# A tile's attention in two places between GEMM steps in place of three

## The chip, the core and the metric

The kernel runs on one core of a Trainium2 chip: TensorE (PE) for matrix products, VectorE (DVE), ScalarE (ACT) and GpSimd (POOL) for elementwise work, SyncE (SP) and DMA queues for transfers. The metric is the device time in microseconds (us), the median of several runs.

## What is computed

Three layers after one another, all in float32: a linear attention with a decaying state, a dense feed-forward layer with a clipped-square activation, and a mixture of experts with one expert for each token.

```python
B, H, S, D = 4, 8, 768, 48
for t in range(S):                                   # attention, per batch and head
    y[:, :, t] = einsum('bhd,bhde->bhe', r_t, state + (u * k_t) v_t)
    state = w * state + k_t v_t
h = x @ w_in                                         # 3072 x 384 by 384 x 2048
g = where(h >= 1, h, where(h <= -1, 0, (h + 1)**2 / 4))
x = g @ w_out                                        # 2048 x 384
logits = normed(x) @ normed(expert_emb).T / tau      # 8 experts, top one is taken
out = gate * (relu(x @ w1[e]) @ w2[e])
```

## The kernel before

The change lies in `stage_ab`, which does attention, the dense layer and the logits together, about 31 to 538 us of the profiled execution; the experts (`stage_rc`) follow.

**Tiles.** 3072 tokens are 24 tiles of 128 (`it`; batch `it % 4`, position `it // 4`). Attention is done by tile in chunked form: r and k are scaled by powers of the decay (`scale_r`, `scale_k`, VectorE), transposed by PE (`turn_rk`, four matmuls each), copied to SBUF by ScalarE (`turned_rk`), multiplied into a 128x128 matrix for each head (`scores`), masked by VectorE's predicated copy over a diagonal written before (`causal`), and then used by `make_y` (state part, v part), while `update` multiplies k and v into the new state. `next_state` on VectorE adds this to the old state and scales it by the decay. ScalarE's `rows_y` and VectorE's `rows_low` split y into two float32r halves, the GEMM's moving operand `x0T`.

**The GEMM.** Four tiles are one chunk `c` of 512 tokens, six chunks in all. While PE works on chunk `c` of the dense layer, it does the attention of chunk `c + 1`. A chunk is 16 steps `f`, each a slice of 128 of the 2048 inner columns: the up GEMM of nine 128x512 matmuls into `h_ps[f % 2]` (L935), then, on some steps, attention work, then the down GEMM `down(c, f - 2)`, nine matmuls into `x_ps` (L917). Between up and down lie the elementwise operations of the activation: clamp (VectorE L723), the part above one and the square (ScalarE L499, L500), their sum (VectorE L732) and a split into halves (ScalarE L505, VectorE L710). Each tile has four steps: transposes on `f % 4 == 0`, scores on 1, update and output on 2, nothing on 3. The tiles 0 to 3 are done before the first GEMM; tiles 20 to 23 need no update, as no tile follows in their batch.

**Order.** Each engine's program is one list, written out by hand in these loops; engines meet only at semaphores. `wait(eng, name, step, n)` waits until an event of that step has been counted. PE's list is in order, so a wait stops all that stands behind it; weight loads (PEld) may run ahead of the matmul before them.

**Banks.** PSUM has eight banks: `h_ps` 2, `x_ps` 3, `a_ps` 2 and `l_ps` 1. From tile 4 on a tile's transposes of r and k, its two halves of the scores, the update (in `a_ps[0]`) and y (in `a_ps[1]`) all use `a_ps`. `l_ps` holds the logits of the chunk before (`make_logits` on step 7, `turn_logits` on step 8, VectorE's `logits_out` after it) and once the turned embedding (`emb_turn`, chunk 0, step 14).

## Times and profile before

| | |
|---|---|
| median of 3 runs | 771.16 us (770.61 to 772.4) |
| profiled execution, its own time | 772.4 us |
| its span, first to last instruction | 770.3 us |
| busy: PE, weight loads, VectorE, ScalarE, GpSimd | 94%, 79%, 55%, 40%, 15% |
| L917 and L935, matmuls by high and low weights | 1728 matmuls, about 590 us busy |

Times in the rows are microseconds from the start of the span, durations us in the timeline. A PE matmul's end is modelled: a 128x512 one has a duration of 0.39 us though the next starts 0.23 us after it, and the small ones last 0.27 us. So starts are read, and the start of the last one of a group is the group's end less 0.27 us. PEld are weight loads. In the timeline neighbouring instructions of one kind are one row with their count; in brackets stands the idle time before the row and what ended it.

### The profile page before, as it was taken

The numbers are of one execution on the slowest core, as the hardware profiler recorded it, in microseconds if no ns is written. First come the engines' busy times: TensorE is split into PE (matmuls) and PEld (weight loads), VectorE is DVE, ScalarE is ACT, GpSimd is POOL, SyncE is SP. The second block draws the span as 40 slices with busy tenths as digits, with TensorE's granted clock in tenths as the row PEclk, the third lists the DMA queues.
The fourth block names the chain that finished last, engine by engine and source line by source line (L and its number), as shares of the span: only waits on it lengthen the run. The fifth ranks groups of instructions, "written<-read, shape, count | busy, mean of one in ns | idle before, by whom it ended". The sixth has DMA issues, their size and how long they took to land. (4 is left out here: it accounts for less than half of the span.)

```text
span 770.3 us, 12804 instructions
## 1 busy us (share of the span) xinstructions
PE 727.2 (94%) x4947; PEld 611.1 (79%) x4948; DVE 423.3 (55%) x687; ACT 311.0 (40%) x545; POOL 119.1 (15%) x149
## 2 busy tenths in 40 slices
PE   5899999999999999999999999998099999999995
PEld 4678888878888888888887888886089999998995
DVE  6778787756667566756666554543543222223321
ACT  3467665444454345444453445444232212122120
POOL 6200022222211222222122100000420000000000
PEclk9999999999999999999999999999589999999998
DMA  8793112111120112111010001001530220202011
GB/s 151 203 220 76 32 32 63 31 31 31 33 68 16 31 32 63 32 31 31 11 42 3 1 1 42 1 0 42 164 127 1 83 82 2 83 1 82 15 66 41
DMA packets 88316, 40.36 MB, mean 52 GB/s; under 512 B 77112, under 2 KB 84928, under 8 KB 88256
## 3 DMA queue, kind: packets, MB, share of 16 engines
q1 hardware_dynamic: 86400, 34.61, 18.0%
q10 hardware_dynamic: 1856, 4.93, 1.7%
q8 instruction: 39, 0.64, 0.4%
q14 instruction: 21, 0.17, 0.1%
HBM read 30.10 MB, written 9.44 MB: 51 GB/s over the span
## 5 line engine op out<-in xcount | busy, mean ns | idle before, releaser
L917 PE MATMUL x_ps<-g_p,wout_hi 128*128 128x512 f32 x576 | 185.5, 403 | 0.2
L935 PE MATMUL h_ps<-x0T,win_hi 128*128 128x512 f32 x576 | 179.2, 393 | 1.9 <-DVE x0T L638 1.9
L499 ACT ACTIVATE above<-h_ps,minus_one 128x512 f32<-128x512 f32 x96 | 65.9, 687 | 180.1 <-DVE mid L723 179.6
L935 PEld LDWEIGHTS h_ps<-x0T,win_hi 128*128 128x128 f32 x576 | 108.0, 189 | 25.2 <-DVE x0T L638 2.2
L917 PEld LDWEIGHTS x_ps<-g_p,wout_hi 128*128 128x128 f32 x576 | 103.1, 188 | 26.7 <-issue 4.4
L723 DVE TENSOR_SCALAR mid<-h_ps 128x512 f32<-128x512 f32 x96 | 66.2, 690 | 99.8 <-PE h_ps L935 99.6
L1472 PE MATMUL ch_ps<-x_p,w_p 128*128 128x512 f32 x432 | 109.1, 400 | 12.2 <-DVE w_p L1538 12.2
L935 PE MATMUL h_ps<-x0T,win_lo 128*128 128x512 f32 x288 | 112.9, 392 | 0.0
L917 PE MATMUL x_ps<-g_p,wout_lo 128*128 128x512 f32 x288 | 112.6, 391 | 0.0
L732 DVE TENSOR_TENSOR mid<-mid,above 128x512 f32<-128x512 f32 x96 | 75.5, 787 | 65.4 <-ACT mid L500 65.4
L1461 PE MATMUL cy_ps<-w_p,h_p 128*128 128x384 f32 x576 | 107.7, 336 | 0.0
L1461 PEld LDWEIGHTS cy_ps<-w_p,h_p 128*128 128x128 f32 x576 | 102.0, 188 | 3.8 <-issue 0.2
L1472 PEld LDWEIGHTS ch_ps<-x_p,w_p 128*128 128x128 f32 x432 | 82.3, 192 | 28.6 <-issue 13.0
L1550 DVE SCALAR_TENSOR_TENSOR h_p<-ch_ps,h_p 128x512 fp32r<-128x512 f32 x48 | 33.2, 691 | 123.0 <-ACT h_p L1418 123.0
L1418 ACT ACTIVATE h_p<-ch_ps 128x512 fp32r<-128x512 f32 x48 | 28.7, 597 | 158.8 <-PE ch_ps L1472 158.8
L505 ACT ACTIVATE g_p<-mid 128x512 fp32r<-128x512 f32 x96 | 60.7, 632 | 69.4 <-DVE mid L732 69.4
L710 DVE TENSOR_TENSOR g_p<-mid,g_p 128x512 fp32r<-128x512 f32 x96 | 81.8, 852 | 0.7 <-ACT g_p L505 0.7
L388 POOL TENSOR_TENSOR sc_m<-ident,q 128x1024 f32<-128x1024 f32 x17 | 32.3, 1897 | 264.5 <-DVE q L608 264.5
L500 ACT ACTIVATE mid<-mid,half_col 128x512 f32<-128x512 f32 x96 | 68.4, 712 | 0.0
L917 PEld LDWEIGHTS x_ps<-g_p,wout_lo 128*128 128x128 f32 x288 | 54.1, 188 | 12.1
L935 PEld LDWEIGHTS h_ps<-x0T,win_lo 128*128 128x128 f32 x288 | 54.4, 189 | 11.6
L259 POOL TENSOR_TENSOR ruk<-rkv,u_rep 128x384 f32<-128x384 f32 x17 | 24.0, 1412 | 32.3 <-DVE q L608 30.3
(212 smaller groups left out, 628.5 us busy)
## 6 DMA issues: line engine op xcount, KB each, us to landing
xr<-xT_scratch SPq DMA_DIRECT2D x8, 768.0 KB, 4.8
rkv<-in_v SPq DMA_DIRECT2D x24, 192.0 KB, 2.9
xT_scratch<-xbuf ACTq DMA_DIRECT2D x6, 768.0 KB, 4.0
out<-acc SPq DMA_DIRECT2D x12, 384.0 KB, 2.4
rkv<-in_r SPq DMA_DIRECT2D x20, 192.0 KB, 2.9
rkv<-in_k SPq DMA_DIRECT2D x20, 192.0 KB, 3.6
win_raw<-in_moe_w_in SPq DMA_DIRECT2D x48, 64.0 KB, 3.8
wout_raw<-in_moe_w_out SPq DMA_DIRECT2D x4, 768.0 KB, 7.1
```

The costliest lines, as they stand in the source:

```text
L388: raises(pool.tensor_tensor(tile_set(it).sc_m[:, :, :], ident[:, :].rearrange("p (o t) -> p o t", o=1).broadcast_to([P, H, P]), q[:, it % ...
L499: raises(act.activation(above[:, f % 2], h_ps[f % 2][:, :], ACT.Relu, bias=minus_one[:, :]), "over")
L500: raises(act.activation(mid[:, at % NM], mid[:, at % NM], ACT.Square, bias=half_col[:, :], scale=0.5), "squared")
L505: raises(act.activation(g_p[:, at % NG, 0], mid[:, at % NM], ACT.Copy), "g_hi")
L710: raises(dve.tensor_tensor(g_p[:, at % NG, 1], mid[:, at % NM], g_p[:, at % NG, 0].bitcast(FP32), ALU.subtract), "g_lo")
L723: raises(dve.tensor_scalar(mid[:, at % NM], h_ps[f % 2][:, :], -1.0, 1.0, ALU.max, ALU.min), "clamped")
L732: raises(dve.tensor_tensor(mid[:, at % NM], mid[:, at % NM], above[:, f % 2], ALU.add), "g_sum")
L917: last = pe.matmul(x_ps[kk][:, :], (wout_hi, wout_lo)[a][:, f, cols], g_p[:, at % NG, b], start=(f == 0 and n == 0), stop=(f == NF1 - 1 an ...
L935: last = pe.matmul(h_ps[f % 2][:, :], (win_hi, win_lo)[a][:, f // QF, kk, cols], x0T[:, c % 2, b, kk], start=(kk == 0 and n == 0), stop=(k ...
L1461: last = pe.matmul(y_ps[t][:, 0:HD], h_p[:, f % NH, a, t * P:(t + 1) * P], w2_p[:, b, f], start=(f == 0 and n == 0), stop=(f == NF2 - 1 an ...
L1472: last = pe.matmul(h_ps[f % 2][:, :], w1_p[:, a, kk, f * P:(f + 1) * P], x_p[:, par, b, kk], start=(kk == 0 and n == 0), stop=(kk == KD - ...
L1550: raises(dve.scalar_tensor_tensor(h_p[:, f % NH, 1], h_ps[f % 2][:, :], 0.0, h_p[:, f % NH, 0].bitcast(FP32), ALU.max, ALU.subtract), "h_lo")
```

## The change

The transposes of tile `it + 1` move from step 0 of its own four to step 2 of tile `it`, behind the output. The update moves from step 2 to step 1, behind the scores; it no longer waits for the masked scores. For this the transposed k and the update go to `l_ps` in place of `a_ps[1]` and `a_ps[0]`, and waits order them against the logits and the embedding that use this bank (`logits_through`; `make_logits`, `emb_turn`). The first transposes (tile 4) stay on step 0 of chunk 0. VectorE adds the state (`sum_state`) and scales r and k of the next tile on step 1, behind `causal`, in place of step 3. ScalarE copies the transposed tiles at the end of step 2, behind `rows_y`. `emb_turn` moves from step 14 to 15. The number of matmuls, copies and transfers stays the same.

```diff
--- before.py
+++ after.py
@@ -242,6 +242,18 @@
 
         def tile_set(it):
             return first[it] if it < B else set_a
+
+        def turn_banks(it):
+
+            return tile_set(it).banks if it < B else (a_ps[0], l_ps)
+
+        def state_bank(it):
+
+            return tile_set(it).banks[0] if it < B else l_ps
+
+        def logits_through(eng, it, slot):
+
+            wait(eng, "l_out", it // B - (2 if it % B >= slot else 3))
 
         LAST = NTILE - B
         DIAG_ACT = (0, 1, 2, 4, 5, 6, 7)
@@ -425,7 +437,7 @@
                         wait(act, "y_done", it - 1)
                     for j, dst in enumerate((a.rT, a.kT)):
                         wait(act, "tr_done", it, j + 1)
-                        raises(act.activation(dst[:, :], a.banks[j][:, :], ACT.Copy), "tr_sb")
+                        raises(act.activation(dst[:, :], turn_banks(it)[j][:, :], ACT.Copy), "tr_sb")
 
                 def rows_y(it):
 
@@ -492,17 +504,19 @@
                     for f in range(NF1):
                         it = (c + 1) * B + f // 4
                         at = c * NF1 + f
-                        if attn and f % 4 == 3:
-                            rows_y(it)
                         wait(act, "clamped", c, f + 1)
                         wait(act, "g_sum", c, f - 1)
                         raises(act.activation(above[:, f % 2], h_ps[f % 2][:, :], ACT.Relu, bias=minus_one[:, :]), "over")
                         raises(act.activation(mid[:, at % NM], mid[:, at % NM], ACT.Square, bias=half_col[:, :], scale=0.5), "squared")
-                        if attn and f % 4 == 0:
+                        if c == 0 and f == 0:
                             turned_rk(it)
                         wait(act, "g_sum", c, f + 1)
                         wait(act, "g_used", c, f + 1 - NG)
                         raises(act.activation(g_p[:, at % NG, 0], mid[:, at % NM], ACT.Copy), "g_hi")
+                        if attn and f % 4 == 2:
+                            rows_y(it)
+                            if it + 1 < NTILE:
+                                turned_rk(it + 1)
                         if c == 0 and f % 2 == 1 and f < NF1 - 1:
                             split_wout(f // 2 + 1)
                             if f < NF1 - 3:
@@ -625,11 +639,13 @@
                         wait(dve, "u_done", it)
                         raises(dve.tensor_tensor(state[:, b], a.banks[0][:, 0:HD], step, ALU.mult), "stated")
                         return
-                    wait(dve, "u_done", it)
-                    raises(dve.tensor_tensor(sum_t[:, :], a.banks[0][:, 0:HD], state[:, b], ALU.add), "summed")
                     wait(dve, "summed", it - B)
                     wait(dve, "y_done", it)
                     raises(dve.tensor_tensor(state[:, b], sum_t[:, :], step, ALU.mult), "stated")
+
+                def sum_state(it):
+                    wait(dve, "u_done", it)
+                    raises(dve.tensor_tensor(sum_t[:, :], state_bank(it)[:, 0:HD], state[:, it % B], ALU.add), "summed")
 
                 def rows_low(it):
                     c, b, a = it // B, it % B, tile_set(it)
@@ -716,9 +732,9 @@
                         it = (c + 1) * B + f // 4
                         at = c * NF1 + f
                         if attn and f % 4 == 3:
+                            rows_low(it)
                             if it < LAST:
                                 next_state(it)
-                            rows_low(it)
                         wait(dve, "h_done", c, f + 1)
                         raises(dve.tensor_scalar(mid[:, at % NM], h_ps[f % 2][:, :], -1.0, 1.0, ALU.max, ALU.min), "clamped")
                         if f:
@@ -732,11 +748,14 @@
                         raises(dve.tensor_tensor(mid[:, at % NM], mid[:, at % NM], above[:, f % 2], ALU.add), "g_sum")
                         if attn and f % 4 == 1:
                             causal(it)
+                            if it < LAST:
+                                sum_state(it)
+                            if it + 1 < NTILE:
+                                scale_r(it + 1)
+                                scale_k(it + 1)
                         if c == 0 and f == 0:
                             own_sum(B)
                         if attn and f % 4 == 3 and it + 1 < NTILE:
-                            scale_r(it + 1)
-                            scale_k(it + 1)
                             if it + 1 in OWN_DVE:
                                 own_weight(it + 1)
                             own_sum(it + 1)
@@ -772,18 +791,21 @@
                         wait(pe, "scaled", it - B)
                     if it == B:
                         wait(pe, "stated", 1)
-                        wait(pe, "x_lo", 1)
+                        wait(pe, "x_lo", 3)
                     elif it > B:
-                        wait(pe, "stated", min(it, LAST) - 1)
-                        wait(pe, "x_lo", it - 1)
+                        wait(pe, "masked", it - 1)
+                        wait(pe, "summed", min(it, LAST) - 1 - B)
+                        logits_through(pe, it - 1, 2)
                     for j, src in enumerate((a.rs, a.ks)):
                         for pr in range(NPAIR):
-                            last = pe.transpose(a.banks[j][:, pr * P:(pr + 1) * P], flat(src[:, 2 * pr:2 * pr + 2]), ident[:, :])
+                            last = pe.transpose(turn_banks(it)[j][:, pr * P:(pr + 1) * P], flat(src[:, 2 * pr:2 * pr + 2]), ident[:, :])
                         raises(last, "tr_done")
 
                 def scores(it):
                     a = tile_set(it)
                     wait(pe, "tr_sb", it)
+                    if it >= B:
+                        wait(pe, "x_lo", it - 1)
                     for pr in range(NPAIR):
                         cols = slice(pr * P, (pr + 1) * P)
                         for odd in range(2):
@@ -795,12 +817,16 @@
                 def update(it):
                     v, a = rkv[:, it % B, 2], tile_set(it)
                     v_here(pe, it)
-                    wait(pe, "masked", it)
                     if it < B:
+                        wait(pe, "masked", it)
                         wait(pe, "k_scaled", it)
+                    else:
+                        logits_through(pe, it, 2)
+                        if it == 2 * B:
+                            pe.wait_ge(e_step, 2 + NORM_STEPS + 6)
                     for pr in range(NPAIR):
                         cols = slice(pr * 2 * D, (pr + 1) * 2 * D)
-                        last = pe.matmul(a.banks[0][:, cols], flat(a.ks[:, 2 * pr:2 * pr + 2]), flat(v)[:, cols],
+                        last = pe.matmul(state_bank(it)[:, cols], flat(a.ks[:, 2 * pr:2 * pr + 2]), flat(v)[:, cols],
                                          start=True, stop=True)
                     raises(last, "u_done")
 
@@ -847,6 +873,8 @@
                         return l_ps[t * GROUP:(t + 1) * GROUP, 0:P]
 
                     wait(pe, "l_out", c - 1)
+                    if c < NC - 2:
+                        wait(pe, "tr_sb", (c + 2) * B + 2)
                     for kk in range(KD):
                         wait(pe, "x_out", c, kk + 1)
                         for t in range(TPC):
@@ -898,6 +926,7 @@
 
                 def emb_turn():
                     pe.wait_ge(e_step, 2 + NORM_STEPS + 4)
+                    wait(pe, "tr_sb", 2 * B)
                     for kk in range(KD):
                         pe.transpose(l_ps[:, kk * E:(kk + 1) * E], e_sb[:, kk * P:(kk + 1) * P], ident[0:E, 0:E])
                     pe.matmul(l_ps[0:1, KD * E:KD * E + KD], ones[:, 0:1], in_range[:, :], start=True, stop=True).then_inc(e_turned, 1)
@@ -940,15 +969,17 @@
                             update(3)
                         if attn:
                             it = (c + 1) * B + f // 4
-                            if f % 4 == 0:
+                            if c == 0 and f == 0:
                                 turn_rk(it)
                             if f % 4 == 1:
                                 scores(it)
-                            if f % 4 == 2:
                                 if it < LAST:
                                     update(it)
+                            if f % 4 == 2:
                                 make_y(it)
-                        if c == 0 and f == 14:
+                                if it + 1 < NTILE:
+                                    turn_rk(it + 1)
+                        if c == 0 and f == 15:
                             emb_turn()
                         if c and f == L_SLOT:
                             make_logits(c - 1)
```

## Rows read from the trace of the kernel before

**Rows 1.** Waits of PE: line, releaser, us in total, times, longest.
```profile
PE a_ps L803 <- DVE sc_m L616: 1.5, 1, 1.5
```

**Rows 2.** Timeline of PE (start, duration, instruction), each step's first row.
```profile
266.60 0.62 PE L935 MATMUL h_ps<-x0T,win_hi 128*128 128x512 f32 x2
...
270.69 0.61 PE L935 MATMUL h_ps<-x0T,win_hi 128*128 128x512 f32 x2
...
275.71 0.63 PE L935 MATMUL h_ps<-x0T,win_hi 128*128 128x512 f32 x2
...
281.12 0.62 PE L935 MATMUL h_ps<-x0T,win_hi 128*128 128x512 f32 x2
...
287.99 0.63 PE L935 MATMUL h_ps<-x0T,win_hi 128*128 128x512 f32 x2
```

**Rows 3.** Timeline of PE, 283 to 286 us: update, output, down GEMM.
```profile
283.16 1.03 PE L803 MATMUL a_ps<-rkv,ks 128*128 128x96 f32 x8
284.12 0.65 PE L825 MATMUL a_ps<-rT,state 128*32 128x128 f32 x16
...
285.24 0.62 PE L838 MATMUL a_ps<-sc_m,vz 128*32 128x128 f32 x16
285.79 0.74 PE L917 MATMUL x_ps<-g_p,wout_hi 128*128 128x512 f32 x2
```

**Rows 4.** Timeline of PE, chunk 4, step 2 (output alone) and step 3: first rows.
```profile
389.32 0.62 PE L935 MATMUL h_ps<-x0T,win_hi 128*128 128x512 f32 x2
...
395.30 0.62 PE L935 MATMUL h_ps<-x0T,win_hi 128*128 128x512 f32 x2
```

**Rows 5.** Timeline of PE, 277 to 279 us: scores and the down GEMM.
```profile
277.85 1.16 PE L791 MATMUL a_ps<-rT,kT 48*128 48x128 f32 x16
278.94 0.73 PE L917 MATMUL x_ps<-g_p,wout_hi 128*128 128x512 f32 x2
```

**Rows 6.** Timeline of VectorE, PE and its weight loads, chunk 0, step 6.
```profile
64.44 1.36 DVE L616 COPY_PREDICATED sc_m<-mask,a_ps 128x512 f32<-128x512 int32 x2
...
65.52 0.39 PE L935 MATMUL h_ps<-x0T,win_lo 128*128 128x512 f32 x1
...
65.91 0.97 PEld L803 LDWEIGHTS a_ps<-rkv,ks 128*128 128x128 f32 x8 [0.43 <-issue]
65.94 1.10 PE L803 MATMUL a_ps<-rkv,ks 128*128 128x96 f32 x8
```

**Rows 7.** Timeline of PE and its weight loads, chunk 0, step 0: update, then transposes.
```profile
35.76 0.83 PE L803 MATMUL x_ps<-rkv,ks 128*128 128x96 f32 x6
...
36.32 0.47 PEld L781 LDWEIGHTS a_ps<-ident,rs 128*128 128x128 f32 x4
```

**Rows 8.** Timeline of PE and its weight loads, 17.7 to 18.8 us: transposes of tile 3.
```profile
17.68 0.42 PEld L781 LDWEIGHTS x_ps<-ident,rs 128*128 128x128 f32 x4 [0.26 <-DVE tab_k L685]
...
18.18 0.60 PE L781 MATMUL l_ps<-ident,ks 128*128 128x128 f32 x4
```

**Rows 9.** Timeline of POOL, PE and VectorE, chunk 0, steps 0 to 3.
```profile
34.56 0.24 POOL L380 COPY vz<-rkv 128x64 f32<-128x64 f32 x1 [5.06 <-DMA rkv<-in_v]
...
40.55 0.73 PE L935 MATMUL h_ps<-x0T,win_hi 128*128 128x512 f32 x2
...
42.88 1.33 DVE L616 COPY_PREDICATED sc_m<-mask,a_ps 128x512 f32<-128x512 int32 x2
...
49.24 0.61 PE L935 MATMUL h_ps<-x0T,win_hi 128*128 128x512 f32 x2
```

**Rows 10.** Timeline of PE, POOL and VectorE, chunk 1, steps 4 and 5.
```profile
142.11 1.90 POOL L388 TENSOR_TENSOR sc_m<-ident,q 128x1024 f32<-128x1024 f32 x1 [16.28 <-DVE q L608]
142.58 1.98 DVE L710 TENSOR_TENSOR g_p<-mid,g_p 128x512 fp32r<-128x512 f32 x1
...
144.74 0.62 PE L935 MATMUL h_ps<-x0T,win_hi 128*128 128x512 f32 x2
...
149.98 1.35 DVE L616 COPY_PREDICATED sc_m<-mask,a_ps 128x512 f32<-128x512 int32 x2
```

## The prediction

> **What bounds the kernel now.** I read the page first: the matrix engine (PE) is busy 94% of the span and everything else at most 55%, so the time is PE's own order of work plus its holes. Next the waits of PE: inside the stage that the change touches they hold one hole of note, 1.5 us in front of an update [rows 1]. Then the timeline of PE, where the unit is the step: one "up" GEMM of nine 128x512 matmuls (L935), a place for attention work, one "down" GEMM of nine (L917). A step starts where its first L935 matmul starts. A bare step takes 270.69 - 266.60 = 4.09 us, with eight transposes in its place 5.02, with the scores 5.41, with update and output 6.87 [rows 2]. The chunks of tiles 8 to 19 repeat this to 0.03 us outside the steps that carry the logits. So VectorE and ScalarE decide nothing as long as their results come before PE asks, and a tile's attention costs 0.93 + 1.32 + 2.78 = 5.03 us of PE time.
>
> **What a place costs beyond its work.** Where the shape of the matmuls changes, the next one waits until the array is empty. In the update-and-output place the last of eight update matmuls starts at 283.16 + 1.03 - 0.275 = 283.91 and the first 32-column one at 284.12; the last output matmul starts at 285.24 + 0.62 - 0.27 = 285.59 and the down GEMM at 285.79: 0.20 us each [rows 3]. From transposes or update, which have the GEMM's 128-column shape, no such gap shows. I count the gaps of a tile. Now: GEMM to scores, scores to GEMM, update to output, output to GEMM: four. After: GEMM to scores, scores to update, GEMM to output, output to transposes: four as well. A merged place therefore saves less than "one place fewer" suggests, and I cost each merge by itself.
>
> **1. The update moves behind the scores** (tiles 4 to 19, 16 times). Now it costs the difference between a step with update and output, 6.87 [rows 2], and one with output alone, 395.30 - 389.32 = 5.98 [rows 4]: 0.89 us. Behind the scores it starts on an emptied array. The scores run holds PE from 277.85 to 278.94 [rows 5] whatever follows. A fresh update is in the trace: weights at 65.91, last matmul at 65.94 + 1.10 - 0.275 = 66.765 [rows 6], so 0.86 us, if the next weight load follows at once. That is what an update followed by transposes shows: last matmul at 35.76 + 0.83 - 0.275 = 36.315, next load at 36.32 [rows 7]. Gain 0.03 us, 16 times: **0.45 us**. The trace never shows an update followed by a GEMM. Bounds: 0 (as with transposes) to +0.20 (as with the output), and I take 0, since shape and width are those of the transposes. No gain below 0 is open, the loads being 0.11 apart already.
>
> **2. The transposes of the next tile move behind the output** (tiles 5 to 23, 19 times). Alone they cost 0.93 [rows 2]. On an emptied array they ran from 17.68 to the start of the last one at 18.18 + 0.60 - 0.27 = 18.51 [rows 8]: 0.83 us. The gap after the output is paid by today's output place too, and the return to the GEMM is the one paid today. Gain 0.10 us, 19 times: **1.9 us**. No row has an output followed by transposes. Bounds: 0.05 gained (0.88, if the first starts 0.05 late) and 0.23 (if the whole restart and one gap went).
>
> Here a rule speaks against the change. The Trainium skill, TensorEngine Tiling (Array Packing), section Key Properties, says that changing the tiling mode drains the engine while changing the tile within a mode does not. The trace agrees as far as it goes: 0.20 us at 283.91 and 285.59, none at 36.32. By the rule alone, with four changes of mode before and after, both merges would gain nothing; that is the second rival below.
>
> **3. The holes of the first chunk.** In step 2 of chunk 0 the update waits for the causal copy of tile 4, which ends at 42.88 + 1.33 = 44.21, and the step takes 49.24 - 40.55 = 8.69 instead of 6.87, so 1.82 are lost [rows 9]. After the change this update runs a step earlier and needs no causal copy, only v of tile 4, which POOL was already reading at 34.56 [rows 9]. It fills 0.99 us (0.86 plus the return). Step 2 then starts at 41.5, PE comes to the output at 43.7, and the output, which does need the copy, waits until 44.3: 0.65 lost. Gain 1.82 - 0.65 = **1.17 us**. The transposes of tile 5 behind it want its scaled k: copy to 44.21, then three VectorE operations of 0.55, 44.8, 45.3, 45.8; the output ends at 46.0. So 0.2 us of slack. In step 6 the update began at 65.94 in place of 65.52 + 0.23, for the same reason (copy 64.44 + 1.36 = 65.80) [rows 6]; that hole of **0.2 us** closes, as the copy is then asked for 0.9 us later.
>
> **4. Other edits, at nothing.** ScalarE's copies of the transposed tiles move behind its copy of y; scores want them three GEMM halves later, over 3 us of cover. VectorE's sum of the state, scaling of r and k move from the fourth step of a tile to the second; the scaling of k is what the next transposes now wait for (below). Loads: r, k and v are wanted up to two steps earlier, and SyncE issues them three tiles ahead; if a load came late, PE's whole queue behind the transposes would stand. The logits matmuls wait for the copy out of their bank; ScalarE makes it about 5 us after the up GEMM of step 6 ends (an estimate: five elementwise operations of 0.7 and three copies of 0.5), and PE asks 2.7 + 2.05 + 2.05 = 6.8 after it. The embedding's small matmuls, which shared the place of step 14, get step 15's to themselves: one more departure from the GEMM and return to it, 0.2 us at most, against a small wait of today's step 14 that goes; I take 0.
>
> **The sum** is 0.45 + 1.9 + 1.17 + 0.2 = 3.7 us. On the profiled execution: span 770.3 - 3.7 = 766.6, its time 772.4 - 3.7 = 768.7. The median of the runs, 771.16, lies 1.2 under that execution, so 767.4.
>
> **Rivals.**
> - *The GEMM after the update starts on an emptied array.* For: it does after every other kind of attention matmul but the transposes [rows 3]. Against: rows 7. 16 x 0.20 = 3.2 back: 770.6. Chance 0.10.
> - *Four changes of shape stay four, merging gains nothing.* Only the holes of chunk 0 close: 771.16 - 1.4 = 769.8. Against it speak the 0.93 and 0.83 of transposes in their two surroundings. Chance 0.15.
> - *More is saved:* each merged pair of transposes saves 0.23, so 19 x 0.13 = 2.5 more: 764.9. Chance 0.08.
> - *Slower: the transposes wait for the scaled k in every tile.* Now VectorE scales k in a tile's fourth step; after, right behind the causal copy of the second, and PE's queue stands until it is done. Where it is tightest in the second chunk, the up GEMM of step 5 starts at 144.74 and the copy at 149.98, to 151.33; with 1.65 for three more operations the scaling ends 8.2 us after the GEMM's start, and about 9.1 if VectorE keeps its clock time while PE comes 0.93 earlier. PE asks at 2.05 + 2.2 + 2.05 + 2.05 + 1.75 = 10.1. So 1.0 us of slack. It goes if VectorE is slowed: beside POOL's 1.90 us diagonal at 142.11 its 0.68 us subtraction took 1.98 [rows 10]. Were POOL's work to slide by a step onto the queue behind the copy, four operations would lose some 0.9 each, 3.6 in all, 2.6 beyond the slack. I price it at 0.5 us a tile: 19 x 0.5 = 9.5 lost against the forecast, 776.9. It decides from 0.28 us a tile on, where 19 x 0.28 = 5.3 us eat the gain and another 1.5. Against: POOL starts when q is summed, which comes 0.9 earlier after the change, away from the copy. Chance 0.07.
> - *In chunk 0 the slacks of 0.2 to 0.8 us are not there* and the wait only moves from the update to the transposes: 1 to 2 us of the sum go, 768.4 to 769.4. Chance 0.08.
>
> **How the numbers follow.** The forecast has 0.52. About 0.2% (1.5 us) is what a measurement of this kernel can tell from no change, so faster means under 769.6: the forecast, the larger saving, most of the last rival and a third of the second, 0.72 together. Same: the first, the rest of the second and of the last, 0.21. Slower: 0.07. The range takes the larger saving at its lower end and the first two rivals at its upper, with 0.1% of spread: 764.8 to 770.9.
>
> **What would show it.** Right: scores-and-update steps of 4.09 + 1.32 + 0.86 = 6.27 us, output-and-transposes steps of 5.98 + 0.83 = 6.81, two bare steps of 4.09, so a tile's four steps at 21.26 in place of 21.39. A scores-and-update step of 6.5 is the first rival. An output-and-transposes step of 6.9 or more with no wait is the second, and with a wait for VectorE's scaled k (L583 now) before the transposes the slower one. In chunk 0, step 2 should lose 0.65 us before the output. I am wrong altogether if PE shows waits in chunks 1 to 4.

## Result and profile after

| | before | after |
|---|---|---|
| median of the runs | 771.91 us (16 runs, 769.50 to 773.39) | 768.64 us (16 runs, 767.26 to 770.80) |
| ratio to before, with its 95% interval | | 0.9960 [0.9951, 0.9969] |
| profiled execution, span | 770.3 us | 765.2 us |
| profiled execution, its own time | 772.4 us | 767.3 us |
| from step 1 of chunk 0 to the start of chunk 5 | 424.98 us | 421.92 us |

The change is faster by 0.40%, 3.3 us; the forecast was 3.7 us. The last line of the table is the stretch in which all attention between GEMM steps lies but the first transposes, those of tile 4; it is taken from the first up-GEMM matmul of either end, and it is the measure for everything below (called *the stretch*). It shortened by 3.06 us.

The spans differ by 5.1 us, 2 us more than that. Of these, 1.6 lie in step 0 of chunk 0, where TensorE's clock was granted at half its 2.4 GHz for 3.4 us in the profile of before and not at all in that of after; the busy time by stretch shows it in the column PEclk (the first fence is before, the second after). The same half-speed piece of 3.4 us came back in a second profile of the unchanged new kernel. It comes and goes with either kernel, and I leave step 0 out of all sums.

```profile
31.00:37.40 6.40, 6.40 (x34) 5.63 (x35) 3.20 (x7) 2.42 (x4) 0.41 (x2) 0.73 0.84 188
```

```profile
30.80:35.60 4.80, 4.80 (x34) 4.42 (x34) 3.19 (x7) 2.32 (x4) 0.41 (x2) 1.00 0.78 144
```

**Steps.** In the timeline of PE after, each step's first row in chunk 3 answers to [rows 2]:

```profile
288.95 0.62 PE L964 MATMUL h_ps<-x0T,win_hi 128*128 128x512 f32 x2
...
293.03 0.62 PE L964 MATMUL h_ps<-x0T,win_hi 128*128 128x512 f32 x2
...
299.34 0.62 PE L964 MATMUL h_ps<-x0T,win_hi 128*128 128x512 f32 x2
...
306.13 0.62 PE L964 MATMUL h_ps<-x0T,win_hi 128*128 128x512 f32 x2
...
310.21 0.62 PE L964 MATMUL h_ps<-x0T,win_hi 128*128 128x512 f32 x2
```

These are 4.08, 6.31, 6.79 and 4.08 us: a bare step, scores with update, output with transposes, a bare step. Forecast were 4.09, 6.27, 6.81, 4.09. A tile takes 21.26 us, as forecast, where it took 21.39 by the same rows.

**Inside the two places** (timeline of PE after, answering to [rows 3, 5]). The last update matmul starts at 296.26 + 1.13 - 0.275 = 297.12 and the GEMM at 297.17: a gap of 0.05, not 0.20. The last output matmul starts at 302.59 + 0.62 - 0.27 = 302.94 and the first transpose at 303.14, 0.20 later, just as the GEMM used to. Both figures run from start to start, so they hold the last matmul's own time; what that changes is told in the part on the 0.10 below.

```profile
295.17 1.16 PE L813 MATMUL a_ps<-rT,kT 48*128 48x128 f32 x16
296.26 1.13 PE L829 MATMUL l_ps<-rkv,ks 128*128 128x96 f32 x8
297.17 0.70 PE L946 MATMUL x_ps<-g_p,wout_hi 128*128 128x512 f32 x2
...
302.59 0.62 PE L864 MATMUL a_ps<-sc_m,vz 128*32 128x128 f32 x16
303.14 0.66 PE L801 MATMUL a_ps<-ident,rs 128*128 128x128 f32 x4
303.63 0.60 PE L801 MATMUL l_ps<-ident,ks 128*128 128x128 f32 x4
303.99 0.71 PE L946 MATMUL x_ps<-g_p,wout_hi 128*128 128x512 f32 x2
304.54 0.39 PE L946 MATMUL x_ps<-g_p,wout_lo 128*128 128x512 f32 x1
```

**Waits.** In the stretch the waits of PE after have this one line in place of [rows 1]; no transposes wait for the scaled k anywhere:

```profile
PE a_ps L851 <- DVE sc_m L630: 0.7, 1, 0.7
```

### The profile page after: what moved, and what is told of

It reads as the page before. It is cut to its first block and busy times, and to the rows that moved or that the text cites. A ratio compares the mean times of both kernels' runs of the same rounds, so it can differ in the third digit from the quotient of the medians.

```text
span 765.2 us, 12834 instructions
## 1 busy us (share of the span) xinstructions
PE 722.6 (94%) x4947; PEld 607.1 (79%) x4948; DVE 407.1 (53%) x687; ACT 311.4 (41%) x545; POOL 118.6 (16%) x149
## 5 line engine op out<-in xcount | busy, mean ns | idle before, releaser
L946 PE MATMUL x_ps<-g_p,wout_hi 128*128 128x512 f32 x576 | 182.5, 398 | 0.2 <-DVE g_p L726 0.2
L748 DVE TENSOR_TENSOR mid<-mid,above 128x512 f32<-128x512 f32 x96 | 70.8, 738 | 70.8 <-ACT mid L510 70.7
L726 DVE TENSOR_TENSOR g_p<-mid,g_p 128x512 fp32r<-128x512 f32 x96 | 71.2, 742 | 0.7 <-ACT g_p L515 0.7
L630 DVE COPY_PREDICATED sc_m<-mask,a_ps 128x512 f32<-128x512 int32 x42 | 28.4, 729 | 0.0
```

The source lines that it names most:

```text
L726: raises(dve.tensor_tensor(g_p[:, at % NG, 1], mid[:, at % NM], g_p[:, at % NG, 0].bitcast(FP32), ALU.subtract), "g_lo")
L748: raises(dve.tensor_tensor(mid[:, at % NM], mid[:, at % NM], above[:, f % 2], ALU.add), "g_sum")
L946: last = pe.matmul(x_ps[kk][:, :], (wout_hi, wout_lo)[a][:, f, cols], g_p[:, at % NG, b], start=(f == 0 and n == 0), stop=(f == NF1 - 1 an ...
```

## Experiments

"Sum" is the stretch from step 1 of chunk 0 to chunk 5: 424.98 us before, 421.92 after. Each ratio is to runs of the kernel before made beside that kernel (medians of 771.72, 772.32 and 771.95 us), not to the 771.91 above. My theory after this result: the repeated tiles gain by the transposes' move and chunk 0 by the update's, and the two parts add up. Rival: one of the moves makes the other possible, so that apart they don't give what they give together.

| kernel | median us (runs) | ratio to before | sum us |
|---|---|---|---|
| before, again | 772.24 (1) | | 424.63 |
| after, again | 768.93 (12) | 0.9962 [0.9949, 0.9976] | 421.97 |
| the update's move alone | 771.68 (11) | 0.9996 [0.9983, 1.0008] | 424.02 |
| the transposes' move alone | 772.74 (12) | 1.0016 [1.0001, 1.0030] | 426.00 |
| the same, update without the mask's wait | 771.29 (1) | | 425.37 |
| order inside both places swapped | 773.55 (1) | | 426.38 |
| after with the mask ahead | 768.03 (6) | 0.9942 [0.9924, 0.9959] | 421.06 |
| the same, embedding in step 14 | 767.92 (6) | 0.9944 [0.9930, 0.9959] | 421.59 |
| mask ahead, update ahead of scores | 767.22 (6) | 0.9939 [0.9925, 0.9954] | 420.36 |
| after with a later scaling | 784.64 (4) | 1.0168 [1.0151, 1.0186] | 437.66 |

**1. The kernel before and the changed kernel once more.** No edit; they show how far two profiles of one kernel agree.

> The kernel before, unchanged, once more in profile. Its first profile has a stretch of 3.4 us at the lower clock in step 0 of chunk 0 (step of 6.31 us), the first profile of the changed kernel has none (4.72 us), and its span is 5.1 us shorter, more than my 3.7. Theory: that stretch comes and goes from run to run with either kernel, and 1.6 of the 5.1 us are chance. Then this profile shows either 6.3 or 4.7 us in that step, and all steps behind it as in the first profile to 0.05 us. Rival: the change removes the stretch. Then it is here again, and in no run of the changed kernel.

> The changed kernel, unchanged, timed on the chip of the partial edits. Theory: 3.1 us faster than before (the sum of the steps behind step 0 of chunk 0 in the two profiles, 424.98 against 421.92), ratio 0.996. Rival (the clock stretch belongs to the change): 4.7 us, ratio 0.994. Its profile repeats 6.30 us for a step with scores and update and 6.79 to 6.82 us for one with output and transposes.

Measured: sums of 424.63 and 421.97, each within 0.35 us of its first profile. Step 0 took 7.52 us in this profile of before, with 6.8 us of clock at half speed, and 6.31 in that of after with 3.4. Step 0 does not repeat, so sums are compared without it. The rest repeats to 0.05 us for the kernel after and to 0.35 for that before, whose transposes' steps read 4.99 or 5.02 in one profile and 4.97 to 5.02 in the other; a difference of a few tenths from before is therefore no finding. The small changes of step time below are read against both.

**2. The update's move alone.** Transposes, their banks, the scaling and ScalarE's copies go back to where they were; these are PE's lines of it:

```diff
-                            if c == 0 and f == 0:
+                            if f % 4 == 0:
                                 turn_rk(it)
...
                             if f % 4 == 2:
                                 make_y(it)
-                                if it + 1 < NTILE:
-                                    turn_rk(it + 1)
```

> Only the update moves, behind the scores and into the logits' bank; the transposes keep their own place. Theory (my account, each merge worth its own term): the merge gives 16 x 0.03 = 0.45 us, the hole of chunk 0 shrinks by 0.9 to 1.2 and the one of step 6 closes (0.2), so 1.5 to 1.9 us faster than before, ratio 0.998. Steps: transposes 5.02, scores and update 6.30, output 5.98. Rival (the holes were only moved, not closed): 0.5 us, ratio 0.9994. Rival (a merge is worth a whole restart of 0.2 us): 16 x 0.2 + 1.4 = 4.6, ratio 0.994, with a scores-and-update step of 6.1.

Measured: no change in time that can be told. A repeated tile takes 4.99, 6.30, 5.99 and 4.08, 21.36 us, which is 0 to 0.03 less than before. Of the sum's gain of 0.96, 0.77 lies in chunk 0; another 0.12 lies in chunk 4, which has no update, and is spread of the profiles (against the second profile of before the gain is 0.61). The expected 1.5 to 1.9 us did not come: a miss. In chunk 0 step 2 falls from 8.68 to 6.87: there the hole goes from 1.8 to 0.9, as in the full change. But 0.65 of it comes back in step 8, where the transposes now wait for VectorE (timeline of PE):

```profile
76.83 0.66 PE L793 MATMUL a_ps<-ident,rs 128*128 128x128 f32 x4 [0.42 <-DVE ks L591]
```

**3. The transposes' move alone.** The update goes back to step 2 with its wait for the mask, and the sum of the state and the scaling of k follow it there. The transposes of r no longer wait for the scaled k, but they still wait for the sum, as those of k do.

```diff
                             if f % 4 == 1:
                                 scores(it)
+                            if f % 4 == 2:
                                 if it < LAST:
                                     update(it)
-                            if f % 4 == 2:
                                 make_y(it)
...
+                        if attn and f % 4 == 2:
+                            if it < LAST:
+                                sum_state(it)
+                            if it + 1 < NTILE:
+                                scale_k(it + 1)
```

> Only the transposes move, behind the output; the update stays in front of the output and waits for the masked scores as before, but writes the logits' bank. VectorE then sums the state and scales k between two operations of the same step. Theory: 19 x 0.10 = 1.9 us faster than before and the holes of chunk 0 stay (step 2 of chunk 0 loses 1.8), ratio 0.9975. Steps: scores 5.41, update with output and transposes 6.87 + 0.83 = 7.70. Rival: with one buffer for scaled k, this order makes the transposes wait for a scaling that starts only after the update, and PE stands: PE asks 0.96 + 1.67 = 2.63 us after the up GEMM, VectorE is ready at about 2.4; if it comes 0.4 later than I think, the transposes wait 0.2 in each of 15 tiles, 3 us, and the edit alone is no faster than before. The update and the transposes would then have to move together.

Measured: slower, not faster; a miss. A repeated tile does get its gain: 4.08, 5.40, 7.68, 4.08 are 21.24 us, 0.12 to 0.16 less than before, with no wait. Chunk 0 loses more than the rest wins, and in chunk 4 the three output places with transposes take 0.24 us more than in the changed kernel. The waits of PE name three releasers, and the timeline of step 6 shows the order. The first two rows are VectorE's copy and its sum, the others PE's update and transposes; the transposes start 0.15 after the sum's end at 69.26.

```profile
PE l_ps L835 <- DVE sc_m L630: 2.2, 4, 1.5
PE a_ps L806 <- DVE sum_t L648: 1.4, 3, 0.5
PE a_ps L806 <- DVE ks L597: 0.6, 3, 0.2
```

```profile
64.65 1.35 DVE L630 COPY_PREDICATED sc_m<-mask,a_ps 128x512 f32<-128x512 int32 x2
...
68.71 0.55 DVE L648 TENSOR_TENSOR sum_t<-l_ps,state 128x384 f32<-128x384 f32 x1
...
66.15 1.10 PE L835 MATMUL l_ps<-rkv,ks 128*128 128x96 f32 x8 [0.26 <-DVE sc_m L630]
...
69.41 0.63 PE L806 MATMUL a_ps<-ident,rs 128*128 128x128 f32 x4 [0.49 <-DVE sum_t L648]
```

Two readings were left: the loss comes from the update's wait for the mask, or from VectorE's sum and scaling, which stand behind the clamp of the same step and end last.

**4. The same without the update's wait for the mask.** The one line `wait(pe, "masked", it)` in `update` goes; update, scores and mask lie in different banks.

```diff
                     else:
-                        wait(pe, "masked", it)
                         logits_through(pe, it, 2)
```

> The kernel with only the transposes moved lost 2.1 us in chunk 0 (steps 6, 10 and 14 at 8.63 to 8.69 where 7.7 was expected). This is the same kernel without the update's wait for the masked scores. Theory 1 (the lost cover is at the masked copy: PE comes to it 0.9 earlier, as the transposes no longer stand two steps before): the update runs during that wait, and steps 6, 10 and 14 fall to 7.7 to 7.9. Theory 2 (what ends last is VectorE's sum of the state and the scaling of k, which stand behind clamp and subtraction of a VectorE that is late in chunk 0): the transposes start when they did, and steps 6, 10 and 14 stay at 8.5 to 8.7; only step 2, where the masked copy is latest, gains up to 0.9.

Measured: the sum falls by 0.63, all of it in step 2 of chunk 0 (9.51 to 8.89). Steps 6, 10 and 14 stay at 8.69, 8.62 and 8.62: the wait leaves the update and comes back whole at the transposes, which now wait twice as long for the sum (the output of step 2 waits 0.7 for the mask):

```profile
PE a_ps L806 <- DVE sum_t L648: 3.1, 4, 1.0
```

So in chunk 0 VectorE's sum decides, and in chunk 4 its scaling, by 0.2 us. With update and transposes in one step, the sum must wait for the update's end and the transposes for the sum's, with no GEMM between; in chunks 1 to 3 VectorE is early enough for that, and nothing waits. Only the transposes of k write the bank that the sum reads. How much of the loss would go if those of r did not wait, or with another bank, no run tested.

Together the moves gain 3.06 where alone one gains 0.96 and the other loses 1.02. By chunk, in us (the transposes' move also shifts one tile's transposes, 0.8 to 0.9, from chunk 4 to chunk 0):

| kernel | chunk 0 from step 1 | chunks 1 to 3, mean | chunk 4 |
|---|---|---|---|
| before, two profiles | 81.13, 81.10 | 86.85, 86.78 | 83.31, 83.18 |
| the update's move alone | 80.36 | 86.82 | 83.19 |
| the transposes' move alone | 84.18 | 86.35 | 82.78 |
| after, two profiles | 80.49, 80.53 | 86.47, 86.48 | 82.01, 82.01 |

It is in chunks 0 and 4 that the moves need each other; in chunk 4, which has no update, it is the scaling that stands earlier when both are made. In the repeated tiles the transposes' move gives the whole gain, 0.11 to 0.13 us a tile, the update's gives nothing alone, and beside the other it takes 0.03 a tile back. My theory falls, and its rival stands.

**5. The order inside both places swapped:** update ahead of scores, transposes ahead of the output. The update now waits for the transposed tiles as well, which the scores did for both.

```diff
                             if f % 4 == 1:
-                                scores(it)
                                 if it < LAST:
                                     update(it)
+                                scores(it)
                             if f % 4 == 2:
-                                make_y(it)
                                 if it + 1 < NTILE:
                                     turn_rk(it + 1)
+                                make_y(it)
```

> The changed kernel with the order turned round within each place: update, then scores; transposes, then output. Theory (a change of array shape costs 0.20 us behind small matmuls and 0.09 behind a 128x512 one; work of the GEMM's own shape loses nothing on entry): update first costs 0.76 + 0.20 + 1.09 + 0.12 = 2.17 us in the place against 2.22 measured, so steps of 6.25 in place of 6.30; transposes first costs 0.77 + 0.20 + 1.67 + 0.12 = 2.76 against 2.70 to 2.73, so steps of 6.84. The two nearly cancel. Rival (by count of shape changes leaving the GEMM: none on entry any more, so one change fewer in each place): 0.1 less in both, 6.2 and 6.7. Step 2 of chunk 0 differs: the masked copy now comes 0.9 later, as the scores do, and the transposes ask for scaled k 1.7 earlier, so chunk 0 loses 1 to 4 us, and in chunks 1 to 3 a wait for scaled k shows if the slack there is under 0.8.

Measured: the repeated steps are 6.25 and 6.85 us, against 6.30 and 6.79 to 6.82 (6.25 and 6.84 were expected). In the timeline the update starts right behind the GEMM with no gap (301.14 + 0.23 = 301.37), and the 0.20 us gap stands twice, ahead of the scores (from 301.37 + 1.03 - 0.27 = 302.13) and ahead of the GEMM (from 302.33 + 1.16 - 0.27 = 303.22):

```profile
301.14 0.40 PE L965 MATMUL h_ps<-x0T,win_lo 128*128 128x512 f32 x1
301.37 1.03 PE L830 MATMUL l_ps<-rkv,ks 128*128 128x96 f32 x8
302.33 1.16 PE L813 MATMUL a_ps<-rT,kT 48*128 48x128 f32 x16
303.42 0.73 PE L947 MATMUL x_ps<-g_p,wout_hi 128*128 128x512 f32 x2
303.99 0.39 PE L947 MATMUL x_ps<-g_p,wout_lo 128*128 128x512 f32 x1
```

The four output steps of chunk 0 lost 4.3 us, and the chunk as a whole 4.1 (1 to 4 were expected), since transposes ahead of the output ask for the scaled k 1.7 us sooner (the wait of PE). The order "output, then transposes" is worth that in chunk 0 and under 0.1 us a tile elsewhere, but for 0.2 in one tile of chunk 4.

```profile
PE a_ps L801 <- DVE ks L597: 3.9, 4, 1.9
```

**6. The mask ahead of the activation's sum on VectorE.** The changed kernel still lost 0.88 us in step 2 of chunk 0. Its timeline: the copy stands behind an operation that waits 1.03 us for ScalarE, and PE's output starts 0.26 after the copy's end at 42.52.

```profile
40.57 0.69 DVE L748 TENSOR_TENSOR mid<-mid,above 128x512 f32<-128x512 f32 x1 [1.03 <-ACT mid L510]
41.18 1.34 DVE L630 COPY_PREDICATED sc_m<-mask,a_ps 128x512 f32<-128x512 int32 x2
...
42.78 0.64 PE L851 MATMUL a_ps<-rT,state 128*32 128x128 f32 x16 [0.70 <-DVE sc_m L630]
```

```diff
+                        if attn and f % 4 == 1:
+                            causal(it)
                         wait(dve, "squared", c, f + 1)
                         raises(dve.tensor_tensor(mid[:, at % NM], mid[:, at % NM], above[:, f % 2], ALU.add), "g_sum")
                         if attn and f % 4 == 1:
-                            causal(it)
```

> The changed kernel, with VectorE's causal copy before the sum of the activation in the second step of a tile, not behind it. In the profile of the changed kernel step 2 of chunk 0 takes 7.70 us in place of 6.8: the output waits for this copy, while VectorE sits idle for 1.03 us in front of that sum, waiting for ScalarE's square. Theory (the hole is set by VectorE's order): the copy starts about 1.3 us earlier, step 2 of chunk 0 takes 6.8 to 6.9 us, all other steps stay within 0.03: 0.9 us faster than the changed kernel, about 3.9 us faster than before, ratio 0.995. Rival (set by ScalarE's eight diagonal copies of 2.44 us, in front of the copy): they end at about 39.4 of the unstretched profile and the output is asked for at 42.0, so the copy would have to wait until after 40.7 for this to hold; then step 2 keeps over half of its hole. Rival: the later sum delays the activation and a down GEMM waits: then holes open in steps 2 or 3 of later tiles.

Measured: step 2 takes 6.92 in place of 7.70, the sum is 421.06, 0.86 less, and no later step grows. ScalarE's diagonal copies did not hold the mask back. The waits of PE hold no line of the output's any more in the stretch. The timeline of VectorE shows the copy where the idle time was:

```profile
40.68 0.68 DVE L726 TENSOR_TENSOR g_p<-mid,g_p 128x512 fp32r<-128x512 f32 x1
41.28 1.35 DVE L630 COPY_PREDICATED sc_m<-mask,a_ps 128x512 f32<-128x512 int32 x2
42.52 0.68 DVE L750 TENSOR_TENSOR mid<-mid,above 128x512 f32<-128x512 f32 x1
```

The interval of the ratio overlaps that of after, so the step times show this gain and the medians alone do not.

**7. The embedding back in step 14 as well,** on top of the edit of experiment 6, in `a_ps[1]` ahead of the output, to win the place of its own that it has in step 15.

```diff
                             if f % 4 == 2:
+                                if c == 0 and f == 14:
+                                    emb_turn()
                                 make_y(it)
...
-                        if c == 0 and f == 15:
-                            emb_turn()
```

> As causal_first, and the embedding's small matmuls stand in front of the output of step 14 of chunk 0, in unused columns of y's bank, in place of step 15 alone, where they now cost 4.76 to 4.80 against 4.08. Their own work is 0.40 us (three turns and one product, from one array shape to the next, in the trace of before), so 0.2 to 0.3 us come back: step 14 at 7.2, step 15 at 4.08. Theory: 1.1 to 1.2 us faster than the changed kernel, ratio to before 0.9945. Rival (departure and return are not what that step pays): no more than causal_first.

Measured: step 15 is bare (4.08), but step 14 takes 7.90, more than was expected; a miss. The matmuls wait for the last of VectorE's operations on the embedding, which stands behind the scaling that moved (timeline of VectorE, then of PE):

```profile
106.41 0.55 DVE L597 TENSOR_TENSOR ks<-rkv,tab_k 128x384 f32<-128x384 f32 x1
...
107.46 0.47 DVE L578 TENSOR_SCALAR xsq<-xsq,e_inv,tau_e 8x384 f32<-8x384 f32 x1
...
107.98 0.35 PE L932 MATMUL a_ps<-ident,xsq 8*128 8x8 f32 x3 [0.74 <-DVE xsq L578]
```

In step 15 the embedding costs a place of its own, 0.62 to 0.72 us, and no wait. Against experiment 6 the sum is 0.53 longer, though the medians of the two can't be told apart. Moving it there was right.

**8. The mask ahead, and the update ahead of the scores.** The edit of experiment 6, and in the first place alone the order of experiment 5 with its wait.

```diff
                             if f % 4 == 1:
-                                scores(it)
                                 if it < LAST:
                                     update(it)
+                                scores(it)
```

> The causal masking stands ahead of the sum and the scaling on VectorE, as in causal_first, and inside the place of four TensorE pieces the update now goes ahead of the scores; the output and the transposes stay as in the changed kernel. Theory 1 (what a piece costs is set by its neighbours' shapes, and the price is the one that the steps of the earlier runs show): update then scores cost 6.25 a step as in swapped, in place of 6.30, so 16 steps save 0.8. The logits then lie some 0.95 us later before the masking, and with the masking first on VectorE chunk 0's step 2 stays at 6.9 and steps 6, 10 and 14 at 6.8: the sum from step 1 to chunk 5 is 421.06 - 0.8 = 420.3, and the ratio to the kernel before 0.993. Theory 2 (the slack of the masked logits in chunk 0 is smaller than the 0.95 us that the scores are late): the four output steps of chunk 0 wait up to 0.5 us each, and the 0.8 is given back: sum 421 to 422, ratio 0.995.

Measured: 420.36, where 420.3 was expected, and steps of 6.25 (one of 6.33). The fastest median of the study, 767.22 us, though its interval overlaps those of 6 and 7. Two local rules (the update has the GEMM's shape, so it goes next to the GEMM that is entered without a gap; the mask goes where VectorE idles) add up as computed.

**9. A later scaling.** It prices the slower rival: `scale_r` and `scale_k` move one step on, behind the clamp and the low half of the step in which the transposes stand.

```diff
+                        if attn and f % 4 == 2 and it + 1 < NTILE:
+                            scale_r(it + 1)
+                            scale_k(it + 1)
...
-                            if it + 1 < NTILE:
-                                scale_r(it + 1)
-                                scale_k(it + 1)
```

> The changed kernel with the scaling of the next tile's keys moved one step later on VectorE, behind the last clamp and square of the step in which the transposes now stand; all else as in the changed kernel. It prices the rival in which the transposes come before VectorE has the scaled k of the next tile. The transposes are reached about 1.8 us after the step's first up-GEMM matmul plus the output's 0.95, VectorE can have the scaled k about 1.2 us after its own last write of the step. Theory 1: the wait is 0.6 to 0.7 us in each of 19 tiles, more in chunk 0, where VectorE is late: 12 to 14 us in all, 780 to 783 us. Theory 2 (other work of VectorE stands in the way as well, so that the output of the same tile or the clamps of the next step come late too): over 1 us a tile, above 788. Theory 3 (TensorE's queue reaches the transposes late enough): under 0.2 us a tile, below 773.

Measured: 19 waits, 14.4 us, and the sum rises by 15.7; 784.64 us, 1.6 above the top of what was expected: a miss in size. Repeated tiles lose 0.73 (0.6 to 0.7 expected), but those of chunk 0 lose 0.74, 1.48, 1.29 and 1.35, since VectorE is late there. The waits of PE, then PE's row in chunk 2:

```profile
PE a_ps L801 <- DVE ks L597: 14.4, 19, 1.4
```

```profile
227.09 0.66 PE L801 MATMUL a_ps<-ident,rs 128*128 128x128 f32 x4 [0.65 <-DVE ks L597]
```

## Why the prediction was right

The direction, the step times and the place of the one hole left came as forecast; the size was 3.06 for 3.7 us. By the terms of the sum:

**Update behind scores, 0.45 forecast.** Right in kind. The update costs 6.31 - 5.41 = 0.90 us behind the scores where it cost 0.89 ahead of the output. The gap to the GEMM behind it is 0.05 and not 0, which eats the 0.03. The update's move alone put a tile at 0 to 0.03 under before, and beside the transposes' move it cost 0.03. So it measured -0.03 to 0.03 a tile, at most the term; the rival with 0.20 there is out.

**Transposes behind output, 1.9 forecast.** They cost 6.79 to 6.82 - 5.98 = 0.81 to 0.84, forecast 0.83. Alone they had cost 0.91 in some steps and 0.93 in others (4.99 and 5.02 us; 4.97 to 5.02 in the second profile), and I had set all at 0.93, from a tile that reads 5.02. Both merges together: the stretch's 3.06 less the holes' 1.17 (below) is 1.89, 0.10 for each of 19 tiles, where I had 2.35; with the second profiles of both kernels it is 1.5, 0.08 for each. This is the term that was mis-sized.

**Where the 0.10 comes from.** The Trainium skill (TensorEngine Tiling (Array Packing), Key Properties) says that a change of the tiling mode drains the engine. The runs agree as far as they go: there are four changes of shape before and four after, and none was saved. One changed sides, since the output now follows the GEMM and not the update. It costs the same: 0.09 us over the spacing of the matmuls ahead of it, in 0.20 behind update matmuls that start 0.11 apart and in 0.32 behind GEMM matmuls that start 0.23 apart.

The gain is of another kind, which I did not name: the GEMM behind attention work is slow. Half of a bare step is 2.04 us. From the first matmul of the down GEMM to the next step it took, before, 275.71 - 273.53 = 2.18 behind the transposes, 281.12 - 278.94 = 2.18 behind the scores and 287.99 - 285.79 = 2.20 behind the output [rows 2, 3, 5]; after, 299.34 - 297.17 = 2.17 behind the update and 306.13 - 303.99 = 2.14 behind the transposes. Most of it lies in the first matmul: behind the transposes the third starts 304.54 - 303.99 = 0.55 us after the first, and in experiment 5 behind the scores 303.99 - 303.42 = 0.57, where inside a GEMM it is 0.45. These are the rows of before, then of after, that are not shown elsewhere:

```profile
272.74 0.60 PE L781 MATMUL a_ps<-ident,rs 128*128 128x128 f32 x4
...
273.53 0.72 PE L917 MATMUL x_ps<-g_p,wout_hi 128*128 128x512 f32 x2
```

```profile
301.15 0.39 PE L964 MATMUL h_ps<-x0T,win_lo 128*128 128x512 f32 x1
301.47 0.64 PE L851 MATMUL a_ps<-rT,state 128*32 128x128 f32 x16
```

The books of this tile come out. The down GEMMs lose 0.21 us less than before. The up GEMMs lose 0.06 more, as two of them and not one have a change of shape behind them, and the attention's own runs take 0.01 more (0.79 + 1.09 + 2.63 = 4.51 before; 297.17 - 295.17 = 2.00 and 303.99 - 301.47 = 2.52 after). That leaves 0.14 here and 0.10 in the mean. The experiments agree: the update's move keeps the number of places and gains next to nothing; the transposes' move takes a place away and gains 0.11 to 0.13 a tile. This is bookkeeping that fits, not an experiment on the slow GEMM itself, and why it is slow no run here tells. Part of it is where one draws the line, since behind the transposes its first matmul comes early (0.03 after the last of them, which start 0.11 apart).

**The holes of chunk 0, 1.17 + 0.2 forecast.** Step 2 lost 1.80 us before and loses 0.88 after: 0.92 gained in place of 1.17. I had the output wait until 0.09 after the copy's end, and it started 0.26 after it (experiment 6); the copy's end itself came 2.77 us after the step's start, where I had 2.71. Steps 6, 10 and 14 lost 0.23, 0.11 and 0.59 over a repeated one and lose nothing now, 0.93 gained; of it 0.68 went to the embedding's place in step 15, so 0.25 against the 0.2 forecast. Together 1.17 in place of 1.37. The 0.2 that I allowed at most for the embedding's new place was too low by itself (0.68), but the 0.70 that steps 10 and 14 lost before, of which I had counted nothing, paid for it. That the two cancelled was luck.

**The slower rival** did not come, with more room than I gave it. In chunk 1 the scaled k is ready at 148.75 + 0.55 = 149.30 and the transposes start at 151.45 (VectorE, then PE, after): 2.1 us of slack, where I estimated 1.0. In chunk 3 it is 303.14 - 300.66 = 2.5.

```profile
148.75 0.55 DVE L597 TENSOR_TENSOR ks<-rkv,tab_k 128x384 f32<-128x384 f32 x1
...
151.45 0.65 PE L801 MATMUL a_ps<-ident,rs 128*128 128x128 f32 x4
```

The scaling came 8.0 us after the start of step 5's GEMM, and PE asked 10.1 after it, as computed; what failed was the addend of 0.93 by which I had VectorE keep its clock time. It did not: the copy stood 5.24 us after that GEMM's start before (149.98 - 144.74, [rows 10]) and 5.25 after, so VectorE, which waits for PE's `h_ps` in each step, came earlier together with it. Nor is the price of 0.5 a tile a measured one: with the scaling a whole step later, in experiment 9, the transposes waited 0.76 a tile and the kernel took 16 us more, not 9.5.

**The slacks of chunk 0** were there: the scaled k of tile 5 was ready at 43.34 + 0.59 = 43.93 and the transposes started at 44.45, 0.5 in place of 0.2. Of all tiles' they are the tightest (0.5 to 1.0 in chunk 0, 1.7 to 2.5 behind it): the moves made one at a time, or in the other order, open waits there, and else only in chunk 4. I argued each move of chunk 0 by itself. That the second needs the first, I had not seen, and it would have mattered had the change come as two.

**The median** came at 768.6 for 767.4: 0.75 of that is before's own median, which 16 runs put at 771.91 where I had 771.16, and 0.5 the sum.

**The range,** 764.8 to 770.9, doesn't follow from its own words: 0.1% is 0.8 us, and with it around 764.9 and 770.6 the range is 764.1 to 771.4. The result lies in both.

## What to carry to other kernels

Count places as well as changes of shape: a merge that kept all four changes still saved one slow return to the big GEMM, 0.10 us a tile, and a move from one place to another saved nothing in the repeated tiles. Before moving work past another engine's, ask of each pair of moves whether one makes the other possible: apart, these gained 1.0 and lost 1.0; together they gained 3.1, and all of that difference lay in the first chunk and the last with attention, where PE asked before VectorE was done. When a hole remains, look for the engine that idles ahead of the releaser: swapping two operations of VectorE gained 0.86 us, over a quarter as much again as the whole change.

## What was not expected of the hardware

VectorE got 15 us of its busy time back between 100 and 500 us with the same work: 256.4 us before, 241.3 after. In the groups by line, the subtraction that makes the low half fell from a mean of 894 to 749 ns (the first fence is before, the second after):

```profile
L710 DVE TENSOR_TENSOR g_p<-mid,g_p 128x512 fp32r<-128x512 f32 x77 | 68.8, 894 | 0.0
```

```profile
L726 DVE TENSOR_TENSOR g_p<-mid,g_p 128x512 fp32r<-128x512 f32 x77 | 57.7, 749 | 0.0
```

GpSimd's 1.90 us diagonal used to start as VectorE began a row of such operations, and its subtraction took 1.98 us beside it [rows 10]. After the change the diagonal starts earlier against the steps, where VectorE idles (138.71 to 140.61 in chunk 1, VectorE idle 0.87 of it), and the subtraction there takes 1.05. Over the 77 subtractions the two go together: those that no GpSimd operation overlaps took 0.68 us (60 before, 61 after), the 16 beside the diagonal before 1.67 in the mean, the 11 beside it after 1.05. PE waited for nothing in chunks 1 to 4 of either kernel, so this moved no time of the kernel.

The gap ahead of a matmul of another shape has one size more often than it seems. From start to start it is 0.20 us behind small matmuls, in every order seen here (scores, update, output or transposes ahead of another shape), and behind a 128x512 one 0.09 is left when its own 0.23 is taken off (294.85 + 0.23 = 295.08, scores at 295.17). But the 0.20 holds the last small matmul's own time. Update matmuls and transposes start 0.11 apart, so behind these a change of shape costs 0.09 as well. Behind the scores, of which a pair starts every 0.21, nothing is left over. Work of the GEMM's own shape starts behind a 128x512 matmul with no gap.
